# Diagonal-block inverses read back compact and spread by ScalarE, in a chunked delta-rule attention with two feed-forward layers

## What was changed

`d_read` reads the inverses of a pair by one transfer into a compact tile `dc` (128 x 32 x 16), and not by eight transfers into the diagonal places of `dd`. ScalarE then writes `dd`: four copies of `dc`, each multiplied by a column of zeros and ones in `in_block`, which also write the zeros, so the two clears of `dd` by GpSimd go. On SyncE `d_read` moves from the even step to the end of the odd step before it, behind `d_write`; `l_write` moves behind it; `load_v` is issued one step earlier; `save_y` and `load_rv` come earlier in the list. The state's sum is written in place, without `st_sum`.

```diff
-        def d_read(p, blocks=range(2 * NB)):
-            if p < 2:
-                sp.wait_ge(dd_set, p + 1)
-            wait(sp, x_taken, 4 * (2 * p - 2))
+        def d_read(p):
+            wait(sp, dd_ready, NB * p)
             sp.wait_ge(d_out[p % 2], use(p, 2, 16))
-            for b in blocks:
-                sp.dma_start(*d_block(p, b)).then_inc(d_back[p % 2], 16)
+            blocks = d_scr[p].rearrange("k l x -> (k l) x").rearrange("(l b) (s t) -> (b s) l t", b=2 * NB, t=SB)
+            sp.dma_start(dc[:], blocks).then_inc(d_back[p % 2], 16)
...
         def step(n):
             if n + 7 < NG:
                 load_a(n + 7)
+            if n == 0:
+                load_v(2)
             if n % 2 == 0 and n + 4 < NG:
                 l_read((n + 4) // 2)
             if n + 8 < NG:
                 load_wkb(n + 8)
-            if n % 2 == 0 and 0 < n < NG - 2:
-                d_read((n + 2) // 2)
-            if n + 2 < NG:
-                load_v(n + 2)
             if n > 0:
                 save_y(n - 1)
             if n + 2 < NG:
                 load_rv(n + 2)
-            if n % 2 == 1:
-                if n + 3 < NG:
-                    d_write((n + 3) // 2)
-                if n + 5 < NG:
-                    l_write((n + 5) // 2)
+            if n % 2 == 1 and n + 3 < NG:
+                d_write((n + 3) // 2)
+            if n + 3 < NG:
+                load_v(n + 3)
+            if n % 2 == 1 and n + 3 < NG:
+                d_read((n + 3) // 2)
 
         prologue()
         for n in range(NG):
             step(n)
             beside(sp, n)
+            if n % 2 == 1 and n + 5 < NG:
+                l_write((n + 5) // 2)
...
             if stage == 0:
-                pe.wait_ge(d_back[m // 2 % 2], use(m // 2, 2, 128))
+                pe.wait_ge(dd_ready, NB * (m // 2 + 1))
...
             wait(dve, st_ready, m)
-            dve.tensor_tensor(st_sum[:], heads(pr, NH, HD), st[m % 2][:], ALU.add).then_inc(st_added, 1)
-            dve.wait_ge(st_added, m + 1)
             wait(dve, sn_done, m - 1)
             wait(dve, sv_ready, 2 * (m - 1))
-            dve.tensor_tensor(st[m % 2][:], st_sum[:], prod[m % 9][:, :, T:T + 1].to_broadcast([P, NH, HD]),
+            dve.tensor_tensor(st[m % 2][:], heads(pr, NH, HD), st[m % 2][:], ALU.add).then_inc(st_added, 1)
+            dve.wait_ge(st_added, m + 1)
+            dve.tensor_tensor(st[m % 2][:], st[m % 2][:], prod[m % 9][:, :, T:T + 1].to_broadcast([P, NH, HD]),
                               ALU.mult).then_inc(st_ready, 1)
...
+        def spread_d(p):
+
+            act.wait_ge(d_back[p % 2], use(p, 2, 16))
+            wait(act, x_taken, 4 * (2 * p - 2))
+            blocks = dd[p % 2][:].rearrange("p k g h t -> p (k g h) t")
+            for b in range(NB):
+                act.activation(blocks[:, :, b * SB:b * SB + SB], dc[:], ACT.Copy,
+                               scale=in_block[:, b:b + 1]).then_inc(dd_ready, 1)
...
             if front:
                 spread_a(n + AHEAD)
+            if n % 2 == 0 and n + 2 < NG:
+                spread_d(n // 2 + 1)
             beside(act, n, "mid")
             if 0 < n < NG - 1:
                 take_state(n - 1)
...
-            clear(dd[0], dd_set)
...
-            clear(dd[1], dd_set)
```

More of the change, by code:

```diff
@@ L37, in host_masks @@
                            (t[None, :] // SB < s[:, None] // SB).astype(np.float32), np.eye(P, dtype=np.float32),
-                           one.reshape(P, SB * SB), np.ones((P, SB * SB), np.float32)], axis=1)
+                           one.reshape(P, SB * SB), np.ones((P, SB * SB), np.float32),
+                           (s[:, None] // SB == np.arange(NB)[None, :]).astype(np.float32)], axis=1)
 def attention(nc, ctx, core, front, wkb_in, a_in, rv_in, v_in, masks_in, l_scr, d_scr, x_scr):
@@ L69, in attention @@
     al = al[4:] + al[:4]
-    masks = sb("masks", [P, 2 * T + P + 2 * SB * SB])
+    masks = sb("masks", [P, 2 * T + P + 2 * SB * SB + NB])
     later = masks[:, 0:T]
@@ L74, in attention @@
     unit = masks[:, 2 * T + P:2 * T + P + SB * SB]
-    ones = masks[:, 2 * T + P + SB * SB:]
+    ones = masks[:, 2 * T + P + SB * SB:2 * T + P + 2 * SB * SB]
+    in_block = masks[:, 2 * T + P + 2 * SB * SB:]
     wkb = [early_sb(f"wkb{i}", [P, NH * TP + NH * 2 * T]) for i in range(3)]
@@ L90, in attention @@
     x = ring("x", 2, [P, NH, T])
-    st_sum = sb("st_sum", [P, NH, HD])
     st = ring("st", 2, [P, NH, HD])
@@ L101, in attention @@
     nu = sb("nu", [P, NH, HALF])
+    dc = sb("dc", [P, 4 * NH, SB])
     pa, pq = psum("pa", 1024), psum("pq", 1024)
@@ L107, in attention @@
     masks_loaded = sem("masks_loaded")
-    v_set, rvu_set, dd_set, st_set, sn_set = sem("v_set"), sem("rvu_set"), sem("dd_set"), sem("st_set"), sem("sn_set")
+    v_set, rvu_set, st_set, sn_set = sem("v_set"), sem("rvu_set"), sem("st_set"), sem("sn_set")
     seeds_set, psum_set = sem("seeds_set"), sem("psum_set")
@@ L118, in attention @@
     l_out, l_back, d_out, d_back = sems("l_out", 2), sems("l_back", 2), sems("d_out", 2), sems("d_back", 2)
+    dd_ready = sem("dd_ready")
     first_solve, solve_step = sem("first_solve"), sem("solve_step")
@@ L162, in score_banks @@
         return pq if m in (1, 3, 5) else pa
[L164 to L168, removed]
     def sync(sp, beside):
@@ L258, in prologue @@
             d_write(0)
-            d_read(0, range(0, 2 * NB, 2))
+            d_read(0)
             l_read(1)
@@ L758, in prologue @@
                 take_kbn(m)
-            d_read(0, range(1, 2 * NB, 2))
+            act.wait_ge(masks_loaded, 16)
+            spread_d(0)
             spread_a(AHEAD - 2)
@@ L856, in prologue @@
             clear(rvu[2], rvu_set)
-            clear(dd[1], dd_set)
             pool.wait_ge(rvu_set, 3)
-            pool.wait_ge(dd_set, 2)
             for z in st:
```

## The computation

```python
def attn(r, k, v, w, a, b):            # (4, 8, 768, 40) float32
    state = zeros((B, H, D, D))
    for t in range(S):
        y[:, :, t] = einsum('bhd,bhde->bhe', r_t, state)
        Sa = einsum('bhde,bhe->bhd', state, a_t)
        state = state * w_t[:, :, None, :] - einsum('bhd,bhe->bhde', Sa, b_t) \
                + einsum('bhd,bhe->bhde', v_t, k_t)
    return y

x = attn(...).transpose(0, 2, 1, 3).reshape(3072, 320)
h = x @ w_in                            # 320 -> 1024
h = h * softmax(h); x = layernorm(h) * g_ln @ w_out       # 1024 -> 320
h = x @ w_in2                           # 320 -> 2048
out = (max(h, 0) + alpha * min(h, 0)) @ w_out2            # 2048 -> 320
```

## The kernel as it stood

| | |
|---|---|
| median of three runs | 1005.2 us |
| profiled execution, its own time | 1002.57 us |
| its span | 1000.7 us |
| PE busy | 914.1 us (91%) |
| DVE busy | 629.9 us (63%) |
| ACT busy | 448.9 us (45%) |
| GpSimd (POOL) busy | 242.5 us (24%) |
| on the chain that ended last: SyncE's queue, line 234 (`d_read`) | 10.0% |
| on the same chain: transfers dd<-d_scr | 5.2% |

### Its profile

The page is one execution under the profiler, slowest core; times in us unless marked ns, Lnnn a source line. Parts: engine busy times, 40 slices in busy tenths (PEclk is TensorE's granted clock), DMA queues, the critical chain, the costliest instruction groups (busy, mean ns, idle before and its releaser), DMA issues.

```text
span 1000.7 us, 31734 instructions
## 1 busy us (share of the span) xinstructions
PE 914.1 (91%) x13408; PEld 862.8 (86%) x13408; DVE 629.9 (63%) x1087; ACT 448.9 (45%) x963; POOL 242.5 (24%) x454
## 2 busy tenths in 40 slices
PE   3479899898998989888999999999999999999998
PEld 3368888888887888777999999999999999999998
DVE  7966675766766644457756657475757566565744
ACT  3234544454454543336444435353635344353523
POOL 9676734675555540000000000000000000000000
PEclk9697998999999999999999999999999999999999
DMA  5726665575676543243010000000000000000000
GB/s 159 126 64 152 136 123 133 136 170 117 129 180 141 128 99 89 60 138 111 14 28 1 27 19 10 27 0 26 0 26 0 26 0 26 11 15 14 1 14 14
DMA packets 145440, 67.36 MB, mean 67 GB/s; under 512 B 120188, under 2 KB 131324, under 8 KB 145324
## 3 DMA queue, kind: packets, MB, share of 16 engines
q1 hardware_dynamic: 143212, 65.54, 27.7%
q10 hardware_dynamic: 2112, 0.13, 0.2%
HBM read 45.98 MB, written 19.66 MB: 66 GB/s over the span
## 4 chain that ended last, share of the span: by engine, by line
PE 65%; DVE 9%; DMA 8%; SPq 7%; issue 5%; ACT 3%; POOL 2%; ACTq 0%; DVEq 0%; POOLq 0%
PE acc L1117 6%; PE px L344 5%; PE acc L1118 5%; PE acc L1119 5%; SPq L234 5%; PE mid L1117 4%; PE mid L1118 4%; PE mid L1119 4%; PE bank L1117 3%; PE bank L1118 3%; PE bank L1119 3%; DMA l_scr<-lb 3%; PE pq L406 3%; DMA dd<-d_scr 2%; PE pa L313 2%
## 5 line engine op out<-in xcount | busy, mean ns | idle before, releaser
L1383 POOL TENSOR_TENSOR stats<-stats 128x1 f32<-128x1 f32 x24 | 13.2, 549 | 555.0 <-DVE stats L1445 555.0
L1470 DVE SCALAR_TENSOR_TENSOR stage<-mid,slopes 128x512 f32<-128x512 f32 x96 | 66.4, 691 | 105.9 <-ACT slopes L1311 105.9
L1307 ACT ACTIVATE stage<-mid 128x512 f32<-128x512 f32 x96 | 57.0, 594 | 159.0 <-PE mid L1188 159.0
L1117 PE MATMUL acc<-wo_h,act_h 128*128 128x320 f32 x384 | 121.6, 317 | 6.7 <-DVE act_l L1397 5.9
L1118 PE MATMUL acc<-wo_h,act_l 128*128 128x320 f32 x384 | 118.5, 309 | 0.0
L1119 PE MATMUL acc<-wo_l,act_h 128*128 128x320 f32 x384 | 118.1, 308 | 0.0
L1117 PE MATMUL mid<-zT_h,w_h 128*128 128x256 f32 x384 | 108.2, 282 | 3.8 <-DVE zT_l L1397 3.8
L1118 PE MATMUL mid<-zT_h,w_l 128*128 128x256 f32 x384 | 107.8, 281 | 0.0
L1119 PE MATMUL mid<-zT_l,w_h 128*128 128x256 f32 x384 | 107.6, 280 | 0.0
L1311 ACT ACTIVATE slopes<-stage,minus_alpha 128x256 f32<-128x256 f32 x192 | 87.3, 502 | 3.1
L806 POOL TENSOR_TENSOR al<-al,prod 40x512 f32<-40x512 f32 x48 | 64.5, 1344 | 98.2 <-DMA al<-a_features_first 86.4
(11 more groups left out here) (163 smaller groups left out, 2392.2 us busy)
## 6 DMA issues: line engine op xcount, KB each, us to landing
wkb<-wkb_features_first SPq DMA_DIRECT2D x46, 242.5 KB
rvu<-rv_features_first SPq DMA_DIRECT2D x48, 160.0 KB
l_scr<-lb SPq DMA_DIRECT2D x24, 256.0 KB, 4.3
x_scr<-x SPq DMA_DIRECT2D x24, 256.0 KB, 3.9
al<-a_features_first SPq DMA_DIRECT2D x48, 80.0 KB
sv<-v_time_first SPq DMA_DIRECT2D x48, 80.0 KB, 4.1
out<-y_sb SPq DMA_DIRECT2D x11, 320.0 KB, 2.3
d_scr<-s_x SPq DMA_DIRECT2D x12, 256.0 KB, 3.3
```

The costliest lines, as they stand in the source:

```text
L1117: pe.matmul(o, left[0], right[0], start=start, stop=False)
L1307: act.activation(neg[q % 2][:], mid[q % 2][:], ACT.Relu, scale=-1.0).then_inc(neg_ready, 1)
L1470: dve.scalar_tensor_tensor(out=act_f[q % 2][:], in0=mid[q % 2][:], scalar=0.0, in1=slope[q % 2][:], op0=ALU.max, op1=ALU.add).then_inc(act ...
```

## Measured

The edit cost 0.68% of the run time.

The changed kernel takes 1008.68 us (median of 20 runs, 999.14 to 1013.87) against 1002.64 us (20 runs, 992.82 to 1009.69): ratio 1.0068, 95% interval 1.0036 to 1.0100. All ratios here compare only the fast runs, those within 1.5% of the fastest of their kernel, and so differ a little from the quotient of the medians. Forecast was 987 us, range 976 to 1000, from a start of 1005.2 us, the median of three runs. It came out slightly slower.

A forecast was written before the change was run, and what follows sets the result against it. The prediction took TensorE as busiest, stopped once a pair for dd by a chain through SyncE's list. Removing it gains 24 us over eight pairs, less a third, the opening about even: 1005 minus 17, some 987 us, range 976 to 1000.

The forecast's parts named there:

- the old path: End of odd step, SyncE's list: lb write, read, wkb load, eight issues over 6.71 us; TensorE stood 3.10 us for dd.
- the full gain: Over the eight pairs that wait, removing TensorE's stop for dd gains 24 us if fully realised.
- A step without waits: TensorE's step without the wait takes 13.8 to 14 us, a pair 28 us where the chain has about 31.
- the price of ScalarE's copies: ScalarE's four 128x512 copies cost an estimated 2.5 us a pair, mostly falling into ScalarE's waits.
- the new loop: lb write, 9.1 us until GpSimd's solve, about 13 us solve, inverses' write landing 3.3 us, compact read: 27 to 30 us.
- a third off the gain: Deduction from the 24 us full gain, leaving 17 us taken from 1005.
- that `dc` would be there when ScalarE comes: Inverses read in the odd step reach dc about when ScalarE comes; spread about ten microseconds before TensorE wants them.
- the strongest way to the other side: Loop 32 us or more, ScalarE waiting for dc mid-step: about 1013 us; chance of slower 0.06.
- the opening: One read for eight frees SyncE about 3 us at the start; ScalarE's first spread costs about that.
- The state's sum in place: Writing the state's sum in place moves nothing.

## Afterwards

### Why the prediction was wrong

**Main cause.** The change freed TensorE of one loop and closed another of the same length. The read of the inverses went in front of the next write of lb in SyncE's list, so one turn became: write the inverses and wait till they have landed, read them, write lb, read its diagonal blocks, scale `al`, solve on GpSimd, write the inverses. In the trace a turn takes 31.2 us on average (nine turns), where a pair of steps took 30.8 before. From the write of the inverses to the write of lb it is 5.1 us now and 5.4 before; before, SyncE spent them waiting for the scores, now they go to the landing, the compact read and the slow issue behind it. Two runs show that the solve, and with it this loop, sets the time only since the change: with four of 15 columns left out of GpSimd's solve the changed kernel fell from ratio 1.0068 to 0.9770 of the kernel before (975.96 us), and the chain in the steps became nearly all TensorE; with the same columns left out of the kernel before nothing changed (997.74 against 1001.10 us, ratio 0.9984).

**Right: the old path, that it would go, and what it was worth.** The prediction had TensorE stop once a pair for `dd`, behind eight issues by SyncE, with pairs of 31 us where TensorE alone needs 28, and put the full gain at 24 us. Those stops went. A step without waits, put at 13.8 to 14 us, is 13.74 in the run with the shorter solve, and that run took 24 us less than the kernel before (975.96 against 1000.11). That the two figures agree so well is partly luck: that run also gained 2.5 us in the opening, where its solve is shorter too, and part of its gain is a higher granted clock (0.99 against 0.96). The stops themselves were shorter than the 3.10 us of the pair the prediction looked at, 11.6 us in seven times behind the opening.

**Right: the price of ScalarE's copies.** Estimated 2.5 us a pair, measured 2.56 for the four, and mostly beside the path: with one copy in place of four the ratio was 1.0036 (0.9999 to 1.0073), some 3 us of the 20 that the copies would be worth if they lay on it.

**Wrong: the size of the new loop.** The prediction named this loop, put it at 27 to 30 us, near TensorE's 28, and took a third off the gain for it. It is 31.2 us, which takes the whole gain. The term that was mis-sized is the solve, put at 13 us: it takes 15.6 us on average (12.6 to 17.7), and in the kernel before it already took 15.6 us (237.82 to 253.42; 15.5 on average), so the trace at hand had it. The stretch from the write of lb to the start of the solve, read as 9.1 us from one turn, is 10.5 on average (9.9 before). For landing, compact read and what it does to the write of lb the sum left 4.9 to 7.9 us (27 to 30, less 9.1 and 13), and 5.1 were measured, so that part was allowed for: the transfer issued right behind the compact read took 2.1 to 3.5 us for a weight read and 3.6 to 4.1 us for the write of lb, against 0.6 and 1.3 undisturbed. With the solve at 15.6 us the same sum gives 29.6 to 32.6 us, no gain to speak of.

**Wrong: that `dc` would be there when ScalarE comes.** With the loop late, ScalarE waited for it 16.7 us in seven times behind the opening, in one case 5.38 us, and TensorE then 5.13 us for the right side that ScalarE had behind it. Before, only TensorE's stage 0 waited for the inverses; now they stand in the middle of ScalarE's list with the state behind them. The prediction had described just this, a long loop with ScalarE standing for `dc`, as the strongest way to the other side, at 32 us a loop and about 1013 us, and had given slower a chance of 0.06.

**About even, as forecast: the opening.** It was to gain 3 us and lose 3. SyncE's write of lb came 1.25 us earlier (73.11 against 74.36), and TensorE's first product with `dd` 0.7 us later (49.54 against 48.82), behind ScalarE's copies. Both terms are smaller than forecast; at the third write of the inverses the changed kernel was 1.1 us ahead (98.34 against 99.47).

**The order alone does not mend it.** With the compact read put behind the write of lb the kernel took 994.95 us, ratio 0.9937, 13 us below the changed kernel, so that much lies in that place in the list. The rest of the forecast gain did not come, as the hold-up then fell on the loads of `al`, and the solve took 16.3 us on average, once 19.5. ScalarE's waits for `dc` rose there from 26.4 to 45.8 us while the kernel got faster. With the load of v and the weight read put behind the write of lb as well it was 1002.11 us, ratio 1.0037: these now stood ahead of the loads of `al` that the solve waits for, the load of v with 5.2 us of issue.

**Open.** The medians differ by 6 us. In the two traces the changed kernel falls 3.4 us behind over the nine turns, and yet ends 2 us earlier; so the 6 us are not traced, and only what sets the pace is shown. How much of the lost gain comes through the late write of lb and how much through ScalarE's waits for `dc` isn't separated: no run puts the copies at another place in ScalarE's list. Reading the inverses behind the diagonal read and the loads of `al`, where the old kernel had its reads, wasn't tried with the copies on ScalarE.

The state's sum in place was forecast to move nothing. VectorE's addition takes 0.49 us in both kernels; no run undid it alone.

### What to carry to other kernels

When a transfer is moved earlier in an in-order queue, look at what now stands behind it: write down every loop that runs through that queue, with the slack read from what the queue waits for last (here 52.6 us in 11 waits for the scores), and compare that slack with the landing wait, the issue and the hold-up that are put in. A test that leaves out part of one suspected link, on the changed and on the old kernel, tells which loop sets the pace. Read each term of such a loop from several turns: here a solve taken at 13 us where the trace had 15.6 turned a loss into a forecast gain. And look twice at the place of a transfer of thousands of small rows, even if it is issued by one instruction: it was tried ahead of the write of lb and right behind it, and whatever came next was late each time; the place behind all transfers that the solve waits for was not tried.

### What the runs showed of the hardware

In the changed kernel one transfer of 4096 rows of 64 bytes issued in 0.4 us and landed in 3.9 to 5.3 us, but the next issue on the same queue was slow: over the runs 2.1 to 3.5 us for a weight read (0.6 elsewhere), 2.9 to 4.4 us for the write of lb (1.3), 2.6 to 4.5 us for the loads of `al` (0.7) and 2.9 to 5.2 us for the load of v (1.1). In the kernel before, eight transfers of 512 such rows took 6.71 us to issue in the pair at 267 us, and a load of v right behind eight of them took 1.2 us; joining them shortened their own issues and moved a wait to the neighbour. Why the neighbour is held up, no run shows.

GpSimd's operations of 0.2 to 0.3 us took 1.3 or 2.7 us when VectorE ran its scans and its 128x1024 product, which read both inputs from SBUF. They were not stretched beside VectorE's operations that read PSUM, such as the masking of `pq` (0.29 us at 213.57 in the run with the compact read behind the write of lb). The Trainium skill, GPSIMD Engine Reference, "Key points", has GpSimd share its SBUF interfaces with VectorE, with contention from VectorE instructions that have two SBUF inputs; the traces agree. So the length of the solve depends on where in the step it falls: with all its columns, 14.7 to 15.8 us in the kernel before, 12.6 to 17.7 in the changed kernel and 15.0 to 19.5 with the compact read behind the write of lb.
